# Sparse attention and two FFN layers on one core: two weight splits moved within GpSimd's queue, and the order of TensorE's opening products changed

**Profile.** The page is one execution under the profiler, slowest core; times in us unless marked ns, Lnnn a source line. Parts: engine busy times, 40 slices in busy tenths (PEclk is TensorE's granted clock), DMA queues, the critical chain, the costliest instruction groups (busy, mean ns, idle before and its releaser), DMA issues.

```text
span 1079.4 us, 18574 instructions
## 1 busy us (share of the span) xinstructions
PE 1069.6 (99%) x5797; PEld 917.2 (85%) x5798; DVE 443.2 (41%) x1139; ACT 418.9 (39%) x882; POOL 327.1 (30%) x405
## 2 busy tenths in 40 slices
PE   9999999999999999999999999999999999999998
PEld 9999999978788888888888888888888888888887
DVE  6777777796222342222472223323222323222222
ACT  5888999843222332222462222222222222222222
POOL 8988888854464121221020010001001001000000
PEclk9999999999999999999999999999999999999999
DMA  9987998255611151121231010001001001000001
GB/s 231 229 203 185 235 234 203 70 181 163 236 39 56 42 192 51 52 74 39 98 137 24 17 39 19 19 0 49 21 9 39 29 10 39 0 0 10 29 1 39
DMA packets 59186, 90.22 MB, mean 84 GB/s; under 512 B 7936, under 2 KB 32512, under 8 KB 59136
## 3 DMA queue, kind: packets, MB, share of 16 engines
q1 hardware_dynamic: 53376, 70.72, 24.0%
q0 software_dynamic: 5760, 18.89, 5.1%
HBM read 70.18 MB, written 19.41 MB: 83 GB/s over the span
## 4 chain that ended last, share of the span: by engine, by line
PE 92%; DVE 2%; DMA 2%; ACT 1%; issue 1%; POOL 1%; POOLq 0%; ACTq 0%; DVEq 0%
PE psum L1332 8%; PE psum L1333 8%; PE psum L1334 8%; PE psum L1325 8%; PE psum L1323 8%; PE psum L1324 8%; PE psum L1027 6%; PE psum L1263 4%; PE psum L1002 4%; PE psum L1269 4%; PE psum L1266 4%; PE psum L1232 4%; PE psum L1236 4%; PE psum L1240 4%; PE psum L988 2%; PE psum L989 2%
## 5 line engine op out<-in xcount | busy, mean ns | idle before, releaser
L2156 DVE TENSOR_TENSOR g<-psum,g 128x512 f32<-128x512 f32 x96 | 66.2, 691 | 292.3 <-ACT g L1589 292.3
L1589 ACT ACTIVATE g<-psum 128x512 f32<-128x512 f32 x96 | 57.3, 598 | 305.4 <-PE psum L1325 304.7
L1332 PE MATMUL psum<-w_hi,gT_hi 128*128 128x512 f32 x384 | 151.3, 394 | 0.0
L1334 PE MATMUL psum<-w_hi,gT_lo 128*128 128x512 f32 x384 | 149.6, 390 | 0.0
L1333 PE MATMUL psum<-w_lo,gT_hi 128*128 128x512 f32 x384 | 149.6, 389 | 0.0
L1325 PE MATMUL psum<-x2T,win_lo 128*128 (+1 forms) x384 | 149.5, 389 | 0.0
L1323 PE MATMUL psum<-x2T,win_hi 128*128 (+1 forms) x384 | 149.5, 389 | 0.0
L1324 PE MATMUL psum<-x2T,win_hi 128*128 (+1 forms) x384 | 149.4, 389 | 0.0
L957 POOL DMA_INDIRECT out<-o_out,out_rows x20 | 21.5, 1074 | 409.8 <-ACT o_out L1609 405.2
L1027 PE MATMUL psum<-v_sb,pT 128*128 128x74 f32 x704 | 101.3, 263 | 0.0
L1408 ACT ACTIVATE probs<-s_msk,negmax 128x260 f32<-128x260 f32 (+1 forms) x192 | 93.3, 494 | 9.7 <-issue 7.6
(11 more groups left out here) (315 smaller groups left out, 1904.1 us busy)
## 6 DMA issues: line engine op xcount, KB each, us to landing
qk_raw<-qkT SPq DMA_DIRECT2D x32, 390.0 KB, 5.8
stage<-w SPq DMA_DIRECT2D x12, 1024.0 KB, 8.0
qk_raw<-qkT SPq DMA_DIRECT2D x32, 198.0 KB, 6.9
x<-y_rows SPq DMA_DIRECT2D x24, 256.5 KB, 2.7
vT_sb<-vT SPq DMA_DIRECT2D x16, 384.0 KB, 6.3
v_sb<-vP SPq DMA_DIRECT2D x16, 384.0 KB, 6.5
x_rows<-x_sb SPq DMA_DIRECT2D x16, 384.0 KB, 3.4
win_raw<-w SPq DMA_DIRECT2D x16, 256.0 KB, 3.9
```

Of the source, the lines that this page charges most:

```text
L1332: pe.matmul(psum[:, OB[t], :], gh, hi, start=(f == 0), stop=False)
L1334: return pe.matmul(psum[:, OB[t], :], gT_lo[:, f % 4, t * P:(t + 1) * P], hi, start=False, stop=(f == F2C - 1))
L2156: dve.tensor_tensor(g32[:, f % 2, :], psum[:, FB[f % 2], :], g32[:, f % 2, :], ALU.mult)\
```

**Old kernel.**

| | us |
|---|---|
| median of 3 runs | 1083.77 |
| lowest, highest | 1082.66, 1085.62 |
| the profiled execution's own time | 1081.14 |
| its span in the profile | 1079.4 |
| TensorE matmul busy (PE) | 1069.6 (99%) |
| VectorE busy (DVE) | 443.2 (41%) |
| ScalarE busy (ACT) | 418.9 (39%) |
| GpSimd busy (POOL) | 327.1 (30%) |

**Computes.**

```python
def attention(q, k, v, n_sink=4, window=128):        # (4, 8, 768, 64) each
    scores = q @ k.transpose(0, 1, 3, 2) / sqrt(64)
    keep = (key < n_sink) | ((row - key >= 0) & (row - key < window))
    return softmax(where(keep, scores, -1e9)) @ v

def moe(x, modality_id, w_gate, modality_bias, w1, w2):   # x (3072, 512), E = 8, F = 1024
    logits = x @ w_gate + modality_bias[modality_id]
    e_idx, gate_w = argmax(logits), softmax(logits)[argmax]
    return gate_w * (relu(x @ w1[e_idx]) @ w2[e_idx])     # one expert for each token

def ffn(x, w_in, w_out):                                  # (512, 2048), (2048, 512)
    h = x @ w_in
    return (h * sigmoid(1.702 * h)) @ w_out
```

**Change tried.**

- `OPEN_LATE` goes from 6 to 8: GpSimd makes the low parts of pieces 6 and 7 behind heads 27 and 28 of attention, instead of behind the last head; pieces 8 to 11 stay behind it.
- The second open tile's first product group, `up_open(1, 0, 0)` (four 128x512 products of high parts), goes ahead of `turn_h(0)`, the turning of the first open tile's activations.
- Each half of `sort_tokens` goes ahead of the four `down_open` products that it stood behind.

```diff
-    OPEN_LATE = 6
+    OPEN_LATE = 8
...
             rank_own()
             turn_open(1)
             up_open(0, 1, 1)
+            up_open(1, 0, 0)
             turn_h(0)
-            for hf in range(2):
-                for part in range(2):
-                    up_open(1, hf, part)
+            for hf, part in ((0, 1), (1, 0), (1, 1)):
+                up_open(1, hf, part)
             pe.wait_ge(heads_done, B * H + AHEAD)
+            sort_tokens(0)
             down_open(0, 0, 0)
-            sort_tokens(0)
+            sort_tokens(1)
             down_open(0, 1, 0)
-            sort_tokens(1)
             down_open(0, 0, 1)
             down_open(0, 1, 1)
             turn_h(1)
```

**Outcome.** New time over old: 0.9984, so close to no change.

| | us |
|---|---|
| kernel before, median of 20 runs beside the changed kernel | 1081.76 (1080.35 to 1085.62) |
| changed kernel, median of 20 runs | 1079.74 (1078.51 to 1082.74) |
| ratio changed / before | 0.9984, 95% interval 0.9978 to 0.9990 |
| changed kernel's profiled execution, its span | 1079.57, 1077.8 |

The changed kernel is faster by 0.16%, or 1.7 us (interval 1.1 to 2.4), by the ratio; the two medians are 2.0 us apart, which lies in that interval. The kernel before, whose first three runs had a median of 1083.77 us, has one of 1081.76 us over 20.

The account below looks back on a forecast made before the run. The prediction took TensorE to bound the kernel, so that the change could only close gaps: 0.92 + 0.25 + 0.37 = 1.5 us, less perhaps 0.1 us, off 1083.77 us, giving 1082.4 us, range 1080.9 to 1084.4 us.

Parts of the forecast that it names:

- small VectorE operations were held up by GpSimd's splits: Behind attention, two tiny VectorE operations of 1164 and 1221 ns lose about 1.7 us with two GpSimd splits fewer.
- attention would not pay for the two splits: Between heads, the two moved splits cost 2.6 us against 3.8 us of GpSimd idle time, so attention should not slow.
- the wait for the first tile's low products: TensorE's gap ahead of the first open tile's low products closes as VectorE's subtraction comes earlier: 0.92 us.
- the wait in the turning of activations: TensorE's gap in the turning is filled by four products that are ready by then: 0.25 us.
- the 0.37 us wait for gathered rows: Ahead of the first gathered rows: gather starts about 1.6 us sooner, TensorE comes 1.2 us sooner, closing 0.37 us.
- at a cost of perhaps 0.1 us: The first sort half, now with no products ahead of it, waits for the slots: perhaps 0.1 us.
- The sum, 1.5 us less 0.1: Three closed TensorE gaps, 0.92 + 0.25 + 0.37 = 1.5 us, less perhaps 0.1 us of waiting at the first sort half.
- The forecast time and its range: Whole kernel: 1082.4 us, range 1080.9 to 1084.4 us.
- the time would stay within 0.3%: Whole kernel: within 0.3% with chance 0.88, faster by over 0.3% 0.08, slower by over 0.3% 0.04.

**Why the prediction had the saving but not the time.**

**The main cause.** The changed kernel is 0.16% faster (ratio 0.9984, interval 0.9978 to 0.9990) because GpSimd no longer splits weights while VectorE makes the tile ranks. This is shown by the stage of the open tiles, the stretch from the first product for the two expert tiles that run behind attention to the first product of the next tile. Moving the two splits alone shortened the stage of the open tiles from 28.32 to 26.75 us; TensorE's new order alone lengthened it to 28.88 us; together they gave 26.91 us, and 26.86 us when profiled again. The whole time is too coarse to show the parts: with the two splits alone moved its ratio was 0.9996 (0.9980 to 1.0012).

**That small VectorE operations were held up by GpSimd's splits: right.** Two operations on 18 columns took 1164 and 1221 ns beside the splits and 169 and 177 ns once two splits were gone. With one split moved, the first still took 1.15 us and ended 0.02 us behind the split; the second took 0.18 us. The Trainium skill, page "SBUF — State Buffer", section "SBUF: two separate sides", has VectorE and GpSimd share one pair of ports as an exclusive lock: a VectorE operation that runs in a two-port mode, or that reads two inputs from SBUF while GpSimd reads SBUF too, and a GpSimd operation block each other, and whichever starts first holds the ports for its whole instruction. By that rule an operation of this kind that meets a split lasts until the split ends, and these ends agree. Which mode the two operations ran in no run here shows. Other VectorE operations were not held up beside the same splits: this reduction (timeline of DVE, kernel before) was over at 213.93 us, in the middle of a split (at 1.25 us each from 209.89 us, one ended near 213.6 us and the next near 214.9 us). It took 0.30 us in the changed kernel too.

```profile
213.63 0.30 DVE L1764 TENSOR_REDUCE rank_cnt<-own_rank 128x18 f32<-128x144 f32 x1
```

The two operations lost 2.04 us in all, not the 1.7 us forecast. The forecast took their later twins, 220 and 394 ns on 14 columns, for the duration without splits.

**That attention would not pay for the two splits: right.** From the last split that both kernels make between heads to the end of attention it was 44.59 us before and 44.62 us after.

**That the wait for the first tile's low products would give back 0.92 us: right in mechanism, too small in size.** With the splits alone moved, TensorE was 1.51 us ahead by the first tile's second group of low products. The four products behind the listed 0.92 us of idle time began 1.10 us earlier in the stage, and the next group followed them after 0.93 us instead of 1.04, so the gap cost 1.21 us; the other 0.30 us was a second wait on the same VectorE chain, which the view of PE doesn't list and the view of the weight loads does (timeline of PEld, kernel before):

```profile
218.52 0.77 PEld L1157 LDWEIGHTS psum<-win_hi,openT_lo 128*128 128x128 f32 x4 [1.36 <-DVE openT_lo L1956]
...
220.68 0.19 PEld L1191 LDWEIGHTS psum<-seen,ones 128*128 128x128 f32 x1 [0.47 <-DVE onehot L1740]
```

**That filling the wait in the turning of activations would give 0.25 us: right, again too small.** With the splits moved, adding the four products ahead of the turning took the stage from 26.75 to 26.30 us: 0.45 us.

**That the early sort would help to start the gather sooner and so save the 0.37 us wait for gathered rows, at a cost of perhaps 0.1 us: wrong.** Putting the sort back in its old place, all else as changed, shortened the stage from 26.91 to 26.30 us: the early sort cost 0.61 us. Three things were not as forecast.

- The wait at the sort was longer. It is listed as 0.36 us, and TensorE began the sort about 0.5 us later than it was free: 229.94 us, against 228.51 + 0.91 = 229.42 us by the pace of one group of products every 0.91 us.
- The gather did not start sooner for it. VectorE writes the gather's indices (L2035) behind a 2.28 us weight split of its own (L2016), and L2035 began 18.00 us into the stage with the early sort and 17.97 us with the sort in its old place. In the kernel before it was 20.00 us. The wait for the rows vanished from the list because TensorE itself came 0.62 us later.
- That wait held up nothing. Behind it TensorE needs the second open tile's low parts (`hT_lo`), which VectorE makes behind another 2.28 us weight split, and this one starts only when the first open tile's output has been moved (L2102). From the start of L2102 to the end of the stage it was 4.63 to 4.65 us in all eight profiles, whether 0.47 us of waiting for the rows lay between or none. In the kernel before the weight load of these low products already waited for `hT_lo`. So what counts is when the first open tile's output is ready, and the wait at the sort put that off by 0.62 us: 22.27 us into the stage against 21.65.

Timeline of DVE, changed kernel:

```profile
231.98 2.28 DVE L2016 TENSOR_TENSOR win_lo<-win_raw,win_hi 128x2048 fp32r<-128x2048 f32 x1
234.18 0.18 DVE L2035 TENSOR_SCALAR gather_i<-psum 128x32 int32<-128x32 f32 x1
...
238.45 0.75 DVE L2102 TENSOR_SCALAR open_ys<-psum,open_gates 128x512 f32<-128x512 f32 x1 [0.92 <-PE psum L1179]
239.12 2.28 DVE L2113 TENSOR_TENSOR w_lo<-stage,w_hi 128x2048 fp32r<-128x2048 f32 x1
241.31 1.28 DVE L1964 TENSOR_TENSOR hT_lo<-psum,hT_hi 128x512 fp32r<-128x512 f32 x2
```

Timeline of DVE with the sort put back (stage from 216.97 us):

```profile
234.94 0.18 DVE L2035 TENSOR_SCALAR gather_i<-psum 128x32 int32<-128x32 f32 x1
...
238.62 0.75 DVE L2102 TENSOR_SCALAR open_ys<-psum,open_gates 128x512 f32<-128x512 f32 x1 [0.34 <-PE psum L1179]
...
241.49 1.28 DVE L1964 TENSOR_TENSOR hT_lo<-psum,hT_hi 128x512 fp32r<-128x512 f32 x2
```

Kernel before, timelines of DVE and of PEld (stage from 215.56 us):

```profile
239.24 0.75 DVE L2102 TENSOR_SCALAR open_ys<-psum,open_gates 128x512 f32<-128x512 f32 x1 [0.33 <-PE psum L1179]
...
242.84 0.76 PEld L1179 LDWEIGHTS psum<-win_hi,hT_lo 128*128 128x128 f32 x4 [0.39 <-DVE hT_lo L1964]
```

**The sum, 1.5 us less 0.1, against 1.41 us in the stage and 1.7 us (1.1 to 2.4) in time: right as a sum, by luck.** The misses cancel: the parts were 1.57 us for the splits and 0.45 us for the filled wait, less 0.61 us for the early sort, where the sum had 0.92, 0.25 and 0.37, less 0.1.

**The forecast time and its range, 1082.4 us and 1080.9 to 1084.4 us: wrong.** The changed kernel's median was 1079.74 us. The step of the forecast that put the time outside the range is the base: the saving was taken off 1083.77 us, the median of three runs, as if that were known exactly. Over 20 runs the kernel before has a median of 1081.76 us, 2.0 us less, which is as much as the whole effect. The profile before the change had hinted at it: its execution took 1081.14 us, less than any of the three runs. The same saving from there would have given 1080.4 us, and the range, which allowed for the saving's error more than for the base's, ended above even that. That the time would stay within 0.3% was right.

**What to carry to other kernels.**

Ask of each small operation on the critical chain how long its twin takes elsewhere. A duration several times the twin's can be a hidden wait; see whether it ends where another engine's long instruction ends, and if so, try moving that instruction out of the stretch. Moving work ahead of other products pays only if its operands are there. A listed wait is worth closing only if nothing behind it is bound to a later time: follow each chain one round further, through the other engines, before adding up closed gaps. When the effect is below 0.3%, the spread of the base belongs in the range: three runs placed the base 2 us off here.

**What the runs showed of the hardware.**

- A VectorE operation of 0.17 us lasted 1.16 us beside GpSimd's splits, while a reduction of 0.30 us beside them did not last longer. The profile books the 1.16 us as the operation's own busy time, not as a wait, so no list of waits shows it.
- The idle time listed for TensorE was not what a wait cost. 0.92 us listed cost 1.21 us and 0.25 us listed cost 0.45 us, but with the sort put back 0.46 us listed ahead of the gathered rows cost nothing, because another chain ended as late.
- In 283 to 285 us the same kernel waited 0.90 us for gathered rows in one execution and not at all in another, while its open stage was the same within 0.05 us.
